# A new static order of the attention steps on three engines, and later weight loads at its end

## The edit

The three lists of steps are replaced by others with the same steps in another order; the products with the values are cut into other pieces. At the end of attention the store of the reciprocals comes ahead of weight load 4, loads 5 to 7 come behind the spreading of the reciprocals, and POOL adds the last values after the splits of chunks 2 and 3 in place of 4 and 6.

```diff
--- before.py
+++ after.py
@@ -39,37 +39,37 @@
 
 PE_ORDER = """
 S1.1 S1.2
-T0.0 T0.1 W2:10-18 S2.0 K0 S2.1 T0.2 S2.2
-T1.0 S3.0 W3:0-9 K1 S3.1 W3:9-10 S3.2 T1.1 T1.2 S4.0
-T2.0 W3:10-12 T2.1 S4.1 K2 S4.2 T2.2 W3:12-13
-T3.0 W3:13-15 S5.0 T3.1 W3:15-17 T3.2 W3:17-18 S5.1 Q0 S5.2
-T4.0 S6.0 V0:0-8 T4.1 S6.1 T4.2 S6.2 Q1 V0:8-11 S7.0 V0:11-13
-T5.0 V0:13-18 S7.1 T5.1 S7.2 T5.2 V1:0-4 Q2 S8.0 V1:4-9
-T6.0 S8.1 V1:9-11 T6.1 S8.2 T6.2 V1:11-13
-T7.0 V1:13-17 T7.1 V1:17-18 S9.0 T7.2 S9.1
-T8.0 S9.2 T8.1 S10.0 V2:0-10 T8.2
+T0.0 T0.1 T0.2 W2:10-14 W2:14-18 K0 S2.0
+T1.0 S2.1 T1.1 S2.2 K1 S3.0 W3:0-4 W3:4-8 T1.2 S3.1 W3:8-10 S3.2
+T2.0 T2.1 S4.0 T2.2 W3:10-13 K2 S4.1 S4.2
+T3.0 T3.1 W3:13-15 T3.2 S5.0 W3:15-18 Q0 S5.1 S5.2
+T4.0 S6.0 T4.1 V0:0-4 V0:4-8 T4.2 Q1 S6.1 S6.2
+T5.0 T5.1 V0:8-13 V0:13-18 S7.0 T5.2 S7.1 S7.2
+T6.0 T6.1 V1:0-4 V1:4-8 Q2 S8.0 T6.2 S8.1
+T7.0 S8.2 T7.1 V1:8-13 V1:13-18 S9.0 T7.2 S9.1 S9.2
+T8.0 T8.1 V2:0-5 S10.0 T8.2 V2:5-10
 """
 ACT_ORDER = """
-H0.0 H0.1 E1.0 E1.1 W2 K0 H0.2
-H1.0 E2.0 E2.1 K1 H1.1 H1.2 E3.0
-H2.0 E3.1 H2.1 K2 H2.2
-H3.0 E4.0 H3.1 E4.1 W3 H3.2 Q0
-H4.0 E5.0 E5.1 H4.1 H4.2 Q1 E6.0 E6.1
-H5.0 V0 H5.1 H5.2 Q2 E7.0 E7.1
-H6.0 H6.1 H6.2
-H7.0 E8.0 H7.1 E8.1 H7.2 V1
-H8.0 H8.1 E9.0 E9.1 H8.2
+H0.0 H0.1 H0.2 E1.0 K0 E1.1 W2
+H1.0 H1.1 K1 E2.0 E2.1 H1.2
+H2.0 H2.1 E3.0 H2.2 E3.1 K2
+H3.0 H3.1 E4.0 H3.2 W3 E4.1 Q0
+H4.0 H4.1 E5.0 H4.2 Q1 E5.1
+H5.0 H5.1 E6.0 E6.1 V0 H5.2
+H6.0 H6.1 E7.0 Q2 E7.1 H6.2
+H7.0 H7.1 E8.0 V1 E8.1 H7.2
+H8.0 H8.1 E9.0 H8.2 E9.1
 """
 DVE_ORDER = """
-L0.0 L0.1 R M2.0 M2.1 M2.2 K0 L0.2 M3.0
-L1.0 M3.1 M3.2 K1 L1.1 M4.0 L1.2
-L2.0 M4.1 L2.1 M4.2 K2 L2.2
-L3.0 M5.0 L3.1 M5.1 M5.2 L3.2 Q0
-L4.0 M6.0 M6.1 M6.2 L4.1 L4.2 Q1 M7.0 M7.1
-L5.0 M7.2 L5.1 L5.2 M8.0 Q2 M8.1
-L6.0 M8.2 L6.1 L6.2
-L7.0 M9.0 L7.1 M9.1 M9.2 L7.2
-L8.0 L8.1 M10.0 M10.1 M10.2 L8.2
+L0.0 L0.1 L0.2 R M2.0 K0 M2.1 M2.2
+L1.0 K1 M3.0 L1.1 M3.1 M3.2 L1.2
+L2.0 L2.1 M4.0 L2.2 M4.1 K2 M4.2
+L3.0 L3.1 M5.0 L3.2 M5.1 M5.2 Q0
+L4.0 M6.0 L4.1 L4.2 M6.1 M6.2 Q1
+L5.0 L5.1 M7.0 M7.1 M7.2 L5.2
+L6.0 L6.1 M8.0 Q2 M8.1 M8.2 L6.2
+L7.0 L7.1 M9.0 M9.1 M9.2 L7.2
+L8.0 M10.0 L8.1 L8.2 M10.1 M10.2
 """
 
 
@@ -334,12 +334,9 @@
             move_values(i, 1)
         load_weights(3)
         move_values(PAIRS - 1, 2)
+        send_recips(PAIRS - 1)
         load_weights(4)
-        load_weights(5)
-        load_weights(6)
         move_values(PAIRS - 1, 3)
-        send_recips(PAIRS - 1)
-        load_weights(7)
         spread_recips(PAIRS - 1)
 
     def pool_program(pool, split_weights):
@@ -409,12 +406,10 @@
             if i == PAIRS - 1:
                 split_weights(1)
             add_values(i, 1)
-        split_weights(2)
-        split_weights(3)
-        add_values(PAIRS - 1, 2, split_weights(4))
-        split_weights(5)
-        add_values(PAIRS - 1, 3, split_weights(6))
-        split_weights(7)
+        add_values(PAIRS - 1, 2, split_weights(2))
+        add_values(PAIRS - 1, 3, split_weights(3))
+        for n in range(4, 8):
+            split_weights(n)
         scale(PAIRS - 1)
 
     def pe_program(pe):
@@ -818,7 +813,7 @@
     weights_passed = sem("weights_passed")
     passed = sem("stores_passed")
     TOTAL1 = TILES1 * C1
-    EARLY, EARLY_LOADS = 8, 8
+    EARLY, EARLY_LOADS = 8, 5
 
     def load(sp, n, first, second):
 
```

## What the kernel has to compute

```python
def _attn_ref(q, k, v):                       # q, k, v: (4, 8, 1152, 64)
    q_pool = q.reshape(B, H, S // 2, 2, D).mean(axis=3)
    scores = scale * np.matmul(q_pool, k.transpose(0, 1, 3, 2))
    scores = scores - np.max(scores, axis=-1, keepdims=True)
    attn = np.exp(scores)
    attn = attn / (np.sum(attn, axis=-1, keepdims=True) + 1e-09)
    return np.matmul(attn, v)

x = attn_out.transpose(0, 2, 1, 3).reshape(2304, 512)
h = x @ w_in                                  # (2304, 2048)
g = np.where(h >= 1, h, np.where(h <= -1, 0.0, (h + 1) ** 2 / 4))
x = g @ w_out                                 # (2304, 512)
h = np.maximum(np.maximum(x @ w1, x @ w2), x @ w3)   # (2304, 768)
return h @ w2_out
```

## Baseline

| | before |
|---|---|
| median of three runs | 1262.1 us |
| profiled execution, its own time | 1259.46 us |
| its span in the profile | 1257.7 us |
| PE busy | 1233.3 us (98%) |
| weight loads of PE busy | 1180.0 us (94%) |
| DVE busy | 756.6 us (60%) |
| ACT busy | 616.5 us (49%) |
| POOL busy | 276.0 us (22%) |

### Profiler output for the unedited kernel

How to read it: one execution, slowest core, us unless ns; L and a number is a source line. 1 busy time by engine, 2 the same in 40 slices (tenths; PEclk the granted TensorE clock), 3 DMA queues, 4 the chain that set the end, 5 groups by cost and what they waited for, 6 DMA issues and landing times.

```text
span 1257.7 us, 20668 instructions
## 1 busy us (share of the span) xinstructions
PE 1233.3 (98%) x7661; PEld 1180.0 (94%) x7661; DVE 756.6 (60%) x1575; ACT 616.5 (49%) x1462; POOL 276.0 (22%) x240
## 2 busy tenths in 40 slices
PE   6999999999999999999999999999999999999998
PEld 5989999999998999988999999999999999999998
DVE  5999999999999999954444444444452222222221
ACT  5888888888888888832222222222221111111111
POOL 3133333233333233378200000000480000000000
PEclk9999999999999999999999999999999999999999
DMA  3556666666666664334100000000130000000000
GB/s 94 96 111 112 114 114 114 114 114 115 114 112 114 114 114 77 65 93 140 51 1 1 1 1 1 1 1 1 51 117 1 1 26 26 1 26 26 1 26 26
DMA packets 124610, 76.26 MB, mean 61 GB/s; under 512 B 62560, under 2 KB 111712, under 8 KB 124512
## 3 DMA queue, kind: packets, MB, share of 16 engines
q1 hardware_dynamic: 124512, 74.94, 30.1%
HBM read 47.71 MB, written 4.79 MB: 42 GB/s over the span
## 4 chain that ended last, share of the span: by engine, by line
PE 89%; DVE 5%; ACT 2%; POOL 1%; DMA 1%; issue 1%; SPq 0%; DVEq 0%; POOLq 0%; ACTq 0%
PE hid L893 32%; PE acc L921 15%; PE trans L432 11%; PE values L513 10%; PE scores L496 7%; PE acc L953 6%; PE scores L497 6%; DVE neg_max_parts L642 2%; DVE pT_lo L656 2%; PE trans L452 1%; PE trans L442 1%; POOL w_slots L865 1%; DMA q_raw<-in_moe_w_out 1%; ACT probs L562 1%; DVE X L1105 0%
## 5 line engine op out<-in xcount | busy, mean ns | idle before, releaser
L642 DVE TENSOR_REDUCE neg_max_parts<-scores 128x1 f32<-128x384 f32 x432 | 229.6, 550 | 14.7 <-PE scores L497 9.8
L553 ACT ACTIVATE pT_hi<-trans 128x384 fp32r<-128x384 f32 x432 | 209.3, 498 | 51.1 <-PE trans L432 42.4
L656 DVE TENSOR_TENSOR pT_lo<-trans,pT_hi 128x384 fp32r<-128x384 f32 x432 | 223.8, 549 | 4.9 <-ACT pT_hi L553 4.3
L562 ACT ACTIVATE probs<-scores,neg_max 128x768 f32<-128x768 f32 (+1 forms) x288 | 212.0, 742 | 9.3 <-DVE neg_max L649 8.4
L432 PE MATMUL trans<-ident,probs 128*128 128x128 f32 x1296 | 209.4, 275 | 2.1 <-DVE pT_lo L656 0.6
L496 PE MATMUL scores<-kT,qT 128*128 128x384 f32 x480 | 189.6, 395 | 4.2 <-ACT probs L562 3.5
L432 PEld LDWEIGHTS trans<-ident,probs 128*128 128x128 f32 x1296 | 158.8, 140 | 25.4 <-DVE k_split L663 9.3
L893 PE MATMUL hid<-qT,w_slots 128*128 128x384 f32 x936 | 173.2, 339 | 3.0 <-POOL w_slots L865 3.0
L893 PEld LDWEIGHTS hid<-qT,w_slots 128*128 128x128 f32 x936 | 165.2, 190 | 4.2 <-POOL w_slots L865 3.3
L893 PE MATMUL hid<-x_hi,w_slots 128*128 128x384 f32 x624 | 167.6, 335 | 0.0
L497 PE MATMUL scores<-kT,qT 128*128 128x384 f32 x480 | 162.3, 338 | 0.0
(11 more groups left out here) (99 smaller groups left out, 1785.0 us busy)
## 6 DMA issues: line engine op xcount, KB each, us to landing
kT<-k_split SPq DMA_DIRECT2D x60, 288.0 KB, 5.6
k_raw<-in_k SPq DMA_DIRECT2D x32, 288.0 KB, 6.7
v_raw<-in_v SPq DMA_DIRECT2D x32, 288.0 KB
q_raw<-in_q SPq DMA_DIRECT2D x32, 256.0 KB, 3.3
k_split<-value_all SPq DMA_DIRECT2D x64, 72.0 KB, 2.8
out<-X SPq DMA_DIRECT2D x18, 256.0 KB, 2.8
q_raw<-in_moe_w_out SPq DMA_DIRECT2D x14, 256.0 KB, 3.1
k_raw<-in_moe_w SPq DMA_DIRECT2D x12, 256.0 KB, 3.2
```

The source lines that it names most:

```text
L553: act.activation(*tile_places(pT[0], src, s % TILES, g), ACT.Copy).then_inc(p_hi_done, 1)
L562: act.activation(probs[:, par, :].rearrange("p (n k) -> p n k", n=GROUPS)[:, ns[0]:ns[-1] + 1], scores[:, bank:bank + len(ns), 0:SB], ACT. ...
L642: dve.tensor_reduce(neg_max_parts[:, par, n:n + 1], scores[:, score_banks(s)[n], 0:SB], AX_X, ALU.max, negate=True).then_inc(parts_done, 1)
L656: dve.tensor_tensor(*tile_places(pT[1], src, s % TILES, g), hi.bitcast(F32), ALU.subtract).then_inc(p_lo_done, 1)
```

## A guess before measuring

The prediction took attention as bounded by nearly full PE, DVE and ACT, with at most about 16 us of waits to regain and no bound on losses. 1262 + 3 (attention) + 1 (hand-over) = 1266 us, range 1248 to 1288.

## On the chip

The kernel now needs 1.0% more time.

The changed kernel takes 1273.76 us (median of four runs, 1271.7 to 1276.3) against 1260.78 us for the kernel before beside it. The ratio is 1.0101, 95% interval 1.0069 to 1.0134: about 13 us slower.

The account below looks back on a forecast made before the run.

Parts of the forecast that it names:

- 3 us lost in attention: Attention: a tenth of a microsecond lost at a quarter of 432 groups is 11 us; taken as 3 us.
- 1 us at the hand-over: Behind attention: PE waits an estimated 3 to 5 us instead of 3 us, entered as +1 us.
- No engine has room: Middle 200 us of attention: PE busy 198.27, DVE 187.40, ACT 175.56; the change only alters their waits for one another.
- What the new order could give back: Attention waits: at most some 9 us in 300, about 16 us in all; no order gets all of it.
- The way to the other side: Attention: regular order, exponentials ahead of scores needing their bank, removes most DVE waits; about 1250 us; faster given 0.33.
- the exponential that waits behind more copies: Attention: the new order makes the exponential wait behind more copies; no separate size given.
- the transposes put side by side in the ring of three banks: Attention: two or three transpose groups together; each PSUM bank stays taken for a 498 ns copy and a 548 ns subtraction.
- its delay meets chunk 4: Hand-over: with the store ahead of load 4, the delay falls at about 556 us, when less is in stock.

## Afterwards

### Why the prediction was right on the direction and short on the size

The main cause of the 13 us is that the new ACT list parts the two halves of an exponential with other copies between them, at places where PE soon needs the second half. Each exponential covers three score groups, in two parts. The groups lie in a ring of four banks; in one tile of four the ring wraps between the first two, and the second part covers two groups instead of one. With the new lists alone the kernel took 1.0109 of the time before. With the same lists and both halves together again it took 1.0021, on another chip. Moving one such half in the kernel before cost 0.44%. The second cause is the hand-over to the feed-forward, 5.8 us in the profile.

- The forecast was 1266 us, slower, within 1248 to 1288, from a sum of 3 us lost in attention and 1 us at the hand-over. Measured were 1273.76 us, 13 us more than the kernel before. A range of 40 us holds that easily. The direction rested on an argument without a measured price: what the new order could gain was bounded by the waits, and what it could lose was not.
- "No engine has room" in attention held: PE, DVE and ACT were busy for 99%, 94% and 88% of the middle, and a wait of one step was made up only in part. In the pairs with a wait of 1.79 us before one score group, put there by moving one half in the kernel before, the pair took 33.6 us, about 0.8 us more than in the kernel with both halves together on the same chip, and 1.0 us more than in the kernel before on the chip of the result.
- What the new order could give back was bounded at 9 us in 300 by the waits for DVE. It did give some back: the weight loads of the probabilities' transposes waited 7.0 us for DVE's low parts and not at all for its parts of the keys in 440 us, where they had waited 5.9 and 7.1 us. It was paid twice over in waits of the scores' weight loads for the exponentials, 17.9 us for 5.4. The way to the other side, about 1250 us, asked for each exponential ahead of the scores that need its bank. The new list doesn't do that, and its time didn't come.
- The step that fell short is the loss in attention, taken as 3 us "since the gaps are filled with products". It was some 8 us. In the first pair it was 2.3 us, a part of which may be a lower granted clock. Of the later pairs three lost 1.1 us each, four lost 0.9 us each, and the other seven gained 0.1 us each. The forecast named the exponential that waits behind more copies, but in one sentence without a price. Its stress was on the transposes put side by side in the ring of three banks, and that wasn't the cause: with all of them kept and the halves joined only 0.2% was left. So the direction was right in part by luck, as the cause it stressed cost little. The bank rule of the scores, by which one tile in four needs its second half for two groups, was in the source and wasn't worked through.
- At the hand-over the forecast saw the cause, the store of the reciprocals moved ahead of load 4, so that its delay meets chunk 4. It gave that 3 to 5 us of waiting in place of 3. It was a wait of 7.22 us and 2.64 us lost at the low clock behind it, in place of 3.02 and 1.64. Two things were missed. The loads and moves issued 3 to 4 us behind the store landed 10 to 11 us after their issue, with no chunk beyond 3 loaded, and POOL had to wait for such a move of values before it could split chunk 4. And behind the wait of 7.22 us the granted clock was 0.59 over 7 us, so a part of it at 1.2 GHz. With the store written in 36-byte runs the kernel took 1.0042 of the time before in place of 1.0101, on another chip, and there 6.1 us less than a kernel that differed from it in this store and in two places of ACT's list.
- The new hand-over alone, with the old lists, cost 0.27% (0.06 to 0.47), less than the 5.8 us of the profile. The new lists alone, with the old hand-over, made PE wait 8.1 us for weights there, where the kernel before waited 3.0 us. So the two parts don't simply add. The lists also cost more in attention on the chip of these two kernels, some 12 us for 15 pairs where it was 8.5 us. On that chip the next keys landed 8.7 to 8.9 us after their issue where it had been 6.8 to 7.0, with the old lists too. Whether that is why stays open.

### What to carry to other kernels

A static order has to be read against every phase of its rings: which bank each tile gets, until the pattern repeats. Where the ring length doesn't divide the groups of a tile, follow the waits of all phases, and look at times by phase and not by their mean. When engines run at 90% and more, place first what frees a buffer, and put copies that nobody waits for behind it. Before moving a store of many small runs, ask which load will stand behind it and how many chunks are then in stock.

### What the runs showed of the hardware

A store of 4.5 KB in 1152 runs of 4 bytes held up a 256 KB load issued 3.4 us behind it: it landed 10.9 us after its issue. With the same store in 128 runs of 36 bytes the load, issued 1.7 us behind it, landed after 3.5 us, and the page's packets fell by 1024. The Trainium skill ("DMA: Bandwidth & Descriptors", section "Rules for kernel authors") says that a strided last dimension is lowered to one descriptor per element and should be made contiguous. The packet counts here agree.

After PE had been idle for 7.22 us its granted clock was 0.59 over the next 7 us and 1.00 after that. After idles of 1.79 and 1.20 us in the kernel with the 36-byte runs it stayed high: 12 matmuls took 2.37 us, where behind the 7.22 us they took 4.21. A short idle didn't always leave it high. In the changed kernel's first pair the granted clock was 0.66 from 23 to 28 us, behind an idle of 1.37 us, and with the new lists alone the same idle left it at 1.00.
